# One transfer in place of two for queries and keys, and weights stored in the order in which they are read

## The diff under test

Queries and keys lie in DRAM twice over (128 rows instead of 64), and one transfer fills all 128 partitions, where two filled 64 each. The semaphores therefore count 16 per load instead of 32. w_in, w3 and the last weight matrix are stored on the host so that each partition's part of a transfer is one contiguous run: 2 KB for w_in and 4 KB for w3 instead of runs of 512 bytes, and 4 KB for the last matrix instead of runs of 2 KB. The tile of w3 in SBUF has its two inner dimensions exchanged. The first query load is issued by ScalarE, ahead of all its work, instead of by SyncE. The bytes loaded, the computation and every order table stay as they are.

```diff
             def load_q(s):
...
-                sp.dma_start(q_raw[0:D, s % 2, 0:w], qT[s, :, 0:w]).then_inc(q_loaded[s % 2], 16)
-                sp.dma_start(q_raw[D:P, s % 2, 0:w], qT[s, :, 0:w]).then_inc(q_loaded[s % 2], 16)
+                sp.dma_start(q_raw[:, s % 2, 0:w], qT[s, :, 0:w]).then_inc(q_loaded[s % 2], 16)
...
-                    sp.dma_start(k_raw[0:D, n % 2, :], kT[b, h]).then_inc(k_loaded[n % 2], 16)
-                    sp.dma_start(k_raw[D:P, n % 2, :], kT[b, h]).then_inc(k_loaded[n % 2], 16)
+                    sp.dma_start(k_raw[:, n % 2, :], kT[b, h]).then_inc(k_loaded[n % 2], 16)
...
             load_k(0)
-            load_q(0)
...
                 elif kind == "WO2":
-                    sp.dma_start(wo2_sb[:, rows, :],
-                                 wo2.rearrange("(g p) n -> p g n", p=P)[:, rows, :]).then_inc(wo2_loaded[op[1]], 16)
+                    sp.dma_start(wo2_sb[:, rows, :].rearrange("p g n -> p (g n)"), wo2[op[1]]).then_inc(wo2_loaded[op[1]], 16)
                 elif kind == "W3":
-                    cols = slice(P * op[1], P * op[1] + P)
-                    sp.dma_start(w3T_sb[:, :, cols],
-                                 w3T.rearrange("(g p) f -> p g f", p=P)[:, :, cols]).then_inc(w3_loaded[op[1]], 16)
+                    sp.dma_start(w3T_sb[:, op[1], :], w3T[op[1]]).then_inc(w3_loaded[op[1]], 16)
                 elif kind == "RAW":
...
-                        sp.dma_start(w_raw[:, place, :].rearrange("p (k f) -> p k f", k=KC),
-                                     w_in.rearrange("(k p) f -> p k f", p=P)[:, :, P * i:P * i + P]).then_inc(raw_loaded[place], 16)
+                        sp.dma_start(w_raw[:, place, :], w_in[i]).then_inc(raw_loaded[place], 16)
...
         @block.scalar
         def _(act):
+            nc.scalar.dma_start(q_raw[:, 0, 0:q_width(0)], qT[0, :, 0:q_width(0)]).then_inc(q_loaded[0], 16)
             for _, op in act_order():
                 if kind == "QR":
-                    act.wait_ge(q_loaded[s % 2], 32 * (s // 2 + 1))
+                    act.wait_ge(q_loaded[s % 2], 16 * (s // 2 + 1))
                 elif kind == "KR":
-                    act.wait_ge(k_loaded[n % 2], 32 * (n // 2 + 1))
+                    act.wait_ge(k_loaded[n % 2], 16 * (n // 2 + 1))
...
-                        m = nc.tensor.matmul(ps_y[:, m_ % 2, :], w3T_sb[:, g, P * m_:P * m_ + P], wo2_sb[:, g, :],
+                        m = nc.tensor.matmul(ps_y[:, m_ % 2, :], w3T_sb[:, m_, P * g:P * g + P], wo2_sb[:, g, :],
```

More of the change, by code:

```diff
@@ L1285 @@
     q_rows = np.ascontiguousarray(q).transpose(1, 3, 0, 2).reshape(H, D, TOKENS)
-    qT = np.zeros((STEPS, D, 3 * P), np.float32)
+    qT = np.zeros((STEPS, 2 * D, 3 * P), np.float32)
     for u in range(NU):
@@ L1292 @@
                 to = at + c0 - P * lane
-                qT[H * u:H * u + H, :, to:to + c1 - c0] = q_rows[:, :, UN * u + c0:UN * u + c1]
+                for rows in (slice(0, D), slice(D, 2 * D)):
+                    qT[H * u:H * u + H, rows, to:to + c1 - c0] = q_rows[:, :, UN * u + c0:UN * u + c1]
     vx = np.zeros((B, H, P, KCH, D), np.float32)
@@ L1300 @@
         "qT": qT,
-        "kT": np.ascontiguousarray(k.transpose(0, 1, 3, 2)),
+        "kT": np.concatenate([k.transpose(0, 1, 3, 2)] * 2, axis=2),
         "vx": vx,
-        "w_in": np.ascontiguousarray(moe_w_in),
+        "w_in": np.ascontiguousarray(moe_w_in.reshape(KC, P, FC1, P).transpose(2, 1, 0, 3)).reshape(FC1, P, KC * P),
         "w_out": np.ascontiguousarray(moe_w_out),
@@ L1306 @@
         "w2": np.ascontiguousarray(moe2_w2),
-        "w3T": np.ascontiguousarray(moe2_w3.T),
-        "wo2": np.ascontiguousarray(moe2_w_out),
+        "w3T": np.ascontiguousarray(moe2_w3.reshape(FC2, P, FC2, P).transpose(0, 3, 2, 1)).reshape(FC2, P, F2),
+        "wo2": np.ascontiguousarray(moe2_w_out.reshape(W34_PARTS, FC2 // W34_PARTS, P, DM).transpose(0, 2, 1, 3)).reshape(
+            W34_PARTS, P, FC2 // W34_PARTS * DM),
     }
```

## The program it belongs to

```python
# q, k, v: (4, 8, 576, 64)
scores = (1 / np.sqrt(D)) * np.matmul(q, k.transpose(0, 1, 3, 2))
kth = np.partition(scores, -32, axis=-1)[..., -32:-31]
scores = np.where(scores >= kth, scores, -1000000000.0)
attn = np.exp(scores - np.max(scores, axis=-1, keepdims=True))
attn = attn / (np.sum(attn, axis=-1, keepdims=True) + 1e-09)
x = np.matmul(attn, v).transpose(0, 2, 1, 3).reshape(2304, 512)

h = x @ w_in                       # (512, 2048)
x = (h / (1 + np.exp(-h))) @ w_out # (2048, 512)

a, b = x @ w1, x @ w2              # (512, 1024) each
out = (a * b @ w3) @ w_out2        # (1024, 1024), (1024, 512)
```

## Where the time went without the edit

| | before |
|---|---|
| median of three executions | 1094.37 us |
| profiled execution, its own time | 1094.68 us |
| its span in the profile | 1092.8 us |
| TensorE busy | 1054.6 us, 97% |
| VectorE busy | 920.4 us, 84% |
| ScalarE busy | 773.4 us, 71% |
| GpSimd busy | 630.3 us, 58% |
| DMA packets, moved | 129085, 309.11 MB |
| time of the packets of q1, the queue that SyncE fills | 82.4% of 16 engines' span |

### One profiled run, no edit

One profiled execution on the slowest core, in us unless ns is written; L12 is line 12 of the kernel. 1 busy time (PEld: TensorE's weight loads), 2 busy tenths in 40 slices (PEclk: granted clock), 3 DMA queues, 4 the chain that ended last, 5 costly groups with the idle time before them and its releaser, 6 DMA issues.

```text
span 1092.8 us, 24261 instructions
## 1 busy us (share of the span) xinstructions
PE 1054.6 (97%) x7880; PEld 980.4 (90%) x7880; DVE 920.4 (84%) x2035; ACT 773.4 (71%) x1896; POOL 630.3 (58%) x803
## 2 busy tenths in 40 slices
PE   5999798999999999999999999999999999999998
PEld 2555698999999999999999999999999999999997
DVE  3999999889999999999999998999999999982111
ACT  4777998777776777787767777877687777764221
POOL 4776899756655555666545565765555455543211
PEclk9999999999999999999999999999999999999999
DMA  9999799979985998699859996999589748863962
GB/s 277 322 370 349 243 342 355 310 248 332 353 292 169 318 335 283 206 339 378 318 169 317 329 287 203 314 365 371 171 292 332 255 153 298 313 228 118 355 230 77
DMA packets 129085, 309.11 MB, mean 283 GB/s; under 512 B 14272, under 2 KB 44992, under 8 KB 128960
## 3 DMA queue, kind: packets, MB, share of 16 engines
q1 hardware_dynamic: 128960, 307.55, 82.4%
HBM read 261.88 MB, written 45.61 MB: 281 GB/s over the span
## 4 chain that ended last, share of the span: by engine, by line
PE 66%; DVE 16%; ACT 6%; issue 5%; DMA 3%; POOL 2%; SPq 1%; ACTq 0%; POOLq 0%; DVEq 0%
PE ps_h L1258 6%; PE ps_h L1260 6%; PE ps_h L1259 6%; DVE top L1043 6%; DVE rest L1045 5%; PE ps_s L1145 5%; PE ps_x L1190 4%; PE ps_t L1160 4%; PE ps_y L1242 4%; PE ps_h L1220 4%; PE ps_h L1222 4%; PE ps_h L1221 4%; PE ps_y L1244 3%; PE ps_y L1243 3%; PE ps_y L1202 3%
## 5 line engine op out<-in xcount | busy, mean ns | idle before, releaser
L1043 DVE MAX8 top<-rest 128x8 f32<-128x576 f32 x432 | 310.6, 748 | 0.0
L870 POOL TENSOR_TENSOR g_lo<-gate,g_hi 128x256 fp32r<-128x256 f32 x216 | 159.8, 740 | 218.4 <-ACT g_hi L1008 218.2
L1045 DVE MATCH_REPLACE8 rest<-top,rest 128x576 f32<-128x576 f32 x288 | 213.2, 743 | 0.4
L1242 PE MATMUL ps_y<-g_hi,wout 128*128 128x256 f32 x576 | 165.6, 287 | 4.2 <-POOL g_lo L870 4.2
L1258 PE MATMUL ps_h<-x_hi,w_hi 128*128 128x256 f32 x576 | 164.8, 286 | 4.1 <-DVE x_lo L1100 4.1
L1220 PE MATMUL ps_h<-x_hi,win 128*128 128x256 f32 x576 | 165.8, 288 | 0.0
L1222 PE MATMUL ps_h<-x_hi,win 128*128 128x256 f32 x576 | 162.9, 283 | 0.0
L1260 PE MATMUL ps_h<-x_hi,w_lo 128*128 128x256 f32 x576 | 162.8, 283 | 0.0
L1221 PE MATMUL ps_h<-x_lo,win 128*128 128x256 f32 x576 | 162.7, 282 | 0.0
L1259 PE MATMUL ps_h<-x_lo,w_hi 128*128 128x256 f32 x576 | 162.6, 282 | 0.0
L1244 PE MATMUL ps_y<-g_hi,wout 128*128 128x256 f32 x576 | 162.5, 282 | 0.0
(11 more groups left out here) (84 smaller groups left out, 2784.6 us busy)
## 6 DMA issues: line engine op xcount, KB each, us to landing
win<-win_split SPq DMA_DIRECT2D x135, 512.0 KB, 6.5
wout<-wout_split SPq DMA_DIRECT2D x135, 512.0 KB, 5.4
wout<-w_dram SPq DMA_DIRECT2D x72, 512.0 KB, 5.0
k_split<-k_dram SPq DMA_DIRECT2D x64, 288.0 KB, 5.5
v_split<-v_dram SPq DMA_DIRECT2D x56, 320.0 KB, 5.3
v_dram<-v_split SPq DMA_DIRECT2D x32, 320.0 KB, 6.1
k_raw<-kT SPq DMA_DIRECT2D x64, 144.0 KB, 5.6
k_dram<-k_split SPq DMA_DIRECT2D x32, 288.0 KB, 5.8
```

The source lines that it names most:

```text
L870: nc.gpsimd.tensor_tensor(g_lo[:, n % NR, :], gate[:, n % NG, :], g_hi[:, n % NR, :].bitcast(F32), ALU.subtract).then_inc(g_split, 1)
L1043: nc.vector.max(best[:, 8 * n:8 * n + 8], sc if step == 0 else left).then_inc(topk_step[t % 2], 1)
L1045: nc.vector.match_replace(left, best[:, 8 * n:8 * n + 8], sc if step == 1 else left, BELOW_ALL).then_inc(topk_step[t % 2], 1)
L1242: nc.tensor.matmul(y, hi, gh, start=(f == 0 and d % 2 == 0), stop=False, skip_group_check=True)
```

## On the chip

About level: a run takes 0.32% less time than it did.

The changed kernel takes 1090.84 us (median of 14 executions, 1090.11 to 1095.22), the kernel before, over 14 executions as well, 1094.85 us (1093.69 to 1098.23). The ratio is 0.9968 with a 95% interval of 0.9957 to 0.9979, so 0.32% faster. The forecast of 1090.8 us was met.

A forecast was written before the change was run, and what follows sets the result against it. TensorE was taken to set the time from 220 us on, with the gain made at the start. The terms 0.6 + 1.0 + 2.0 = 3.6 us, kept to the end, gave 1090.8 us, range 1087.0 to 1094.0 us.

The forecast's parts named there:

- From 220 us on TensorE sets the time, and nothing is to be gained there: From 220 us on: TensorE is busy for 277.39 of 280 us and keeps all its work, so no gain.
- One issue less ahead of the first keys shifts the whole start by 0.6 us: At the start: one issue of 0.58 us goes ahead of the first keys, rounded at 4.17 us; counted as 0.6 us.
- VectorE's 3.14 us before the second tile should lose about 1 us: Before VectorE's second tile: about 1 us of 3.14 us idle goes, its scores standing behind the first w3 products.
- The second keys come 2 us sooner, and the wait of 2.03 us before the third tile goes: Keys rounded at 19.35 us come about 2 us sooner; VectorE's whole wait of 2.03 us until 24.77 us counted, 2.0 us.
- Behind 30 us the shift is kept, but does not grow: Behind 30 us: VectorE and TensorE are nearly full, so the 3.6 us shift lasts to the end without growing.
- The rival, large transfers that now collide with a load that the chain needs: Earlier weight transfers delay a needed key or weight load from 5.6 to 9 us, costing 3.4 us; chance of slower 0.06.

## Afterwards

### Why the prediction was right

The prediction was 1090.8 us, from a sum of 0.6 + 1.0 + 2.0 = 3.6 us, with a range of 1087.0 to 1094.0 us; measured were 1090.84 us and a ratio of 0.9968 (0.9957 to 0.9979). The place, the start, was right, and so was the mechanism, fewer and shorter issues in front of the loads that the chain waits for. That the size came out to 0.1 us is luck: of its three terms two were not there and the third was two thirds there (1.3 us in all at the third tile, where the sum puts 3.6 us), and two places that it did not name made up for them (1.5 us up to the fourth tile, 0.9 us behind it).

The main cause: SyncE issues the loads that the chain waits for sooner, in two places of the first 50 us. One transfer of keys in place of two costs 0.39 us of its queue instead of 1.15 us, and the loads of w_in and w_out, behind which the second keys stand, are issued at 4.70 and 5.66 instead of 7.79 and 9.30 us. Four loads of w3 in a row keep the queue for 1.97 instead of 6.58 us, and the sixth keys are issued at 30.68 instead of 38.32 us. With the single transfers alone, the sixteenth tile's transposes on TensorE, the mark at which this stage ends, start at 109.49 us, with the whole change at 109.76 us, and in the kernel before at 113.46 us; the whole span is 3.9 us shorter. In the time the single transfers alone gave a ratio of 0.9975 (0.9965 to 0.9984). The Trainium skill says of two transfers to disjoint halves of the partitions, in "DMA: Bandwidth & Descriptors", "Rules for kernel authors", that one does not gain by them, since both run on all 16 DMA engines, and that one of 128 partitions should be used; the runs agree (a half of the keys took 5.6 us to land, the whole takes 6.0 us, in the median), and here the issue time is what it saves.

Point by point:

- "From 220 us on TensorE sets the time, and nothing is to be gained there": right. TensorE is busy for 277.48 of 280 us (277.39 before), and with two transfers of 64 partitions each put back for the queries and keys of all steps from the ninth on, the ratio was 0.9967.
- "One issue less ahead of the first keys shifts the whole start by 0.6 us": the effect exists, but the change gives it back. With the first queries issued by SyncE, the first keys are rounded at 3.66 us, with ScalarE's issue at 4.29 us, before the change at 4.17 us. In the changed kernel the queries' transfer, issued at the same moment on another engine, and the first w3 load, issued 0.5 us sooner, run beside that of the keys. The term was zero.
- "VectorE's 3.14 us before the second tile should lose about 1 us": it stayed 3.14 us. It was not set by the loads, but by four w3 products that took TensorE 3.58 us. With 18 products of the identity with itself, which nobody reads, put ahead of the first scores, they took 1.88 us, and the idle time was 1.47 us. Durations like these two go with granted clocks of 0.66 and 1.00 further on; at the start itself the profile's clock column shows 1.00 either way.
- "The second keys come 2 us sooner, and the wait of 2.03 us before the third tile goes": the keys came 3.7 us sooner and the wait fell to 0.71 us, 1.3 us of gain. The rest is set by VectorE's own pace, since the copy of those scores stands in ScalarE's order behind work that needs the first tile's end. The fourth tile gained 2.8 us (29.14 to 26.32 us): before, its scores stood behind four w3 products of 3.62 us, behind TensorE's wait of 4.67 us for keys; now these take 1.88 us.
- "Behind 30 us the shift is kept, but does not grow": it grew from 2.8 us at the fourth tile to 3.7 us at the mark. The kernel before had one more wait for keys, the sixth, which took 6.47 us to land beside the last loads of w3, and VectorE idled 2.1 us between 50 and 110 us for it (0.2 us after the change). Contiguous runs of w3 alone had these keys issued 4.7 us sooner, removed the wait and moved the mark by 1.5 us. It lay open in the chain of waits and was passed over because the engines there looked nearly full.
- The rival, large transfers that now collide with a load that the chain needs, for 1097.2 us, did not show: the keys' median landing time is 6.0 us for a whole transfer and was 5.6 us for a half.

Two further causes that the profile suggests were tried. The clock: it fell to 0.66 between 20 and 30 us before and stays at 1.00 now. Yet with the wait ahead of it filled by 17 products that nobody reads, in the kernel before, the clock stayed up and the time was 1095.56 us, a ratio of 1.0007 (0.9998 to 1.0016): the fourth tile came 1.2 us sooner, the mark 0.5 us, since the sixth keys were rounded only 0.7 us sooner (44.58 against 45.33 us). What the clock is worth once these keys come sooner was not run by itself; with the single transfers alone it was at 0.83 from 20 to 30 us, and the mark was no later for it. The number of packets, 12% fewer, has no share that any run shows: the single transfers alone save only 1.3% of them and reach the same mark. Single transfers and contiguous runs overlap: alone they move the mark by 3.97 and 1.58 us, together by 3.70 us. Whether the contiguous runs add anything to the single transfers in the time (0.9968 against 0.9975, with intervals that overlap, and lowest executions of 1090.11 and 1090.15 us) stays open.

### What to carry to other kernels

Where a fixed order of issues feeds a start that waits for data, count the issues ahead of each load of the chain: merging two into one is worth as much as what it moves up, and worth nothing once the pipeline is full. Follow the chain of waits past the first gap before pricing it, since the second gap decides how much of the first one's gain is kept. Filling TensorE's wait at the very start with products that nobody reads, timed to end when the data come, gained another 1.5 us here up to the end of the first stage (1088.97 us in five executions, with an interval that still overlaps that of the changed kernel); with twice as many that end came 1.3 us later than in the changed kernel.

### What the hardware showed that I had not expected

What is issued beside the first keys delays them: they were rounded at 3.66 us with all issues on SyncE's queue, and at 4.29 us when ScalarE issued the queries at 0.73 us, the moment of SyncE's keys. In the other profiles it is 3.49 to 3.63 us without ScalarE's issue and 3.98 to 4.11 us with it, where keys are loaded by one transfer. Which of two things does it is open, since with the queries gone from SyncE's queue the first w3 load is issued there at 1.17 instead of 1.64 us. The time of issuing an unchanged transfer moved as well: the two w_out loads took 1.81 us of SyncE's queue before, 0.96 us with the contiguous runs of all the changed weights alone, 2.42 us with those of w3 alone, and 2.27 us with the single transfers alone, so the time of an issue seems to follow what was put into the queue ahead of it. (The same transfers as before, in the run with 17 products in TensorE's wait, took 2.04 us.)

One kernel's executions differ by more than the change is worth, and the clock goes with it. Nine of the 14 executions of the changed kernel took 1090.1 to 1091.3 us at a mean granted clock of 0.998 or more, three 1092.7 to 1093.0 us at 0.997, and two 1094.6 and 1095.2 us at 0.995. Two profiles show one place of it. In the kernel with two transfers of half the partitions from the ninth step on, the clock stays up from 110 to 120 us (the columns are the stretch and its length, the busy time of TensorE, of its weight loads, of VectorE, ScalarE and GpSimd, the granted clock, the DMA share and GB/s):

```profile
110.00:115.00 5.00, 3.92 (x20) 2.28 (x19) 4.97 (x13) 4.47 (x12) 4.68 (x6) 1.00 0.55 190
115.00:120.00 5.00, 4.52 (x38) 4.16 (x36) 4.96 (x11) 4.94 (x11) 4.25 (x7) 1.00 0.76 247
```

In the changed kernel with the first queries issued by SyncE it falls there, after the same waits:

```profile
110.00:115.00 5.00, 3.92 (x15) 2.38 (x16) 4.97 (x13) 4.43 (x11) 4.68 (x6) 0.72 0.56 189
115.00:120.00 5.00, 5.00 (x33) 3.83 (x32) 3.41 (x6) 3.36 (x8) 2.62 (x4) 0.94 0.50 157
```

The two kernels reach the sixteenth tile's transposes, the mark of the first stage, within 0.21 us of each other (109.70 and 109.91 us); the next tile's transposes start at 115.28 and 117.10 us, 1.6 us further apart, and VectorE idles for it. The spans are 1089.8 and 1091.7 us. A single profile can therefore be off by half of the gain, and the mark, ahead of this place, is the steadier measure.
